# Attention and two expert layers on one core: the first gated feature block as plain products, and other buffers for the weights of the last ones

### Which function is being tuned?

```python
# attention, per head: causal softmax mixed with a memory read
out = g * (phi(q) @ M_prev) / norm + (1 - g) * softmax(q @ k.T / 8) @ v
x = out.transpose(0, 2, 1, 3).reshape(1152, 512)
# gated layer: w1, w2 are 512x1024, w3 1024x1024, w_out 1024x512
a = x @ w1
b = x @ w2
x = ((a * b) @ w3) @ w_out
# experts, e = 0..3: w1[e] 512x1024, w2[e] 1024x512
p = domain_probs / (domain_probs.sum(-1) + 1e-9)
out = sum(p[:, e] * (relu(x @ w1[e]) @ w2[e]))
```

### Which lines change?

1. Block u = 0 of the gated features is no longer in `gated`. `plain(2)` and `plain(1)` take a and b of the two chunks directly, 24 matmuls of 128x384 each, ahead of `combined(0, 0)`. `gated` runs for u = 1 to 7.
2. All sums of x are made on VectorE (`both_parts`, `gated_sum`); GpSimd keeps the sums of the weights. The low parts of those are made in two halves.
3. The raw weights of block u go to buffer (u + 2) % 3. So the two stages are free after the blocks 5 and 6, and the first expert's first weights are loaded into them then, no longer after block 7. The first expert's second pair waits for fewer of the splits.
4. `probabilities()`, the shares of the experts, moves from between `combined(0, 2)` and `combined(0, 3)` to u = 4 on VectorE.
5. The fixed lists of the attention stage (loads and all four compute engines) have other orders; the operations in them are the same. Of these lists nothing is shown below, nor of the waits whose count only shifts by one.

```diff
...
+        def g_buffer(u):
+            return (u + 2) % 3
+        def raw_loads(u):
+            return 32 * ((u - 1) // 3 + 1)
         def g_s(u, i):
-            return [[t[:, i * 256 + c * P:i * 256 + (c + 1) * P] for c in range(2)] for t in (g_hi[u % 2], g_lo[u % 3])]
+            return [[t[:, i * 256 + c * P:i * 256 + (c + 1) * P] for c in range(2)] for t in (g_hi[u % 2], g_lo[g_buffer(u)])]
...
             def load_raw(u):
-                b = u % 3
-                if u == 0:
-                    sp.wait_ge(b0_done, FT)
-                elif u < 3:
-                    sp.wait_ge(ab_lo, (0, 6, 8)[u])
+                b = g_buffer(u)
+                if u == 1:
+                    sp.wait_ge(b1_done, 2)
+                elif u < 4:
+                    sp.wait_ge(ab_lo, (6, 8)[u - 2])
                 else:
-                    sp.wait_ge(g3_done, u - 2)
+                    sp.wait_ge(g3_done, u - 3)
                 for i, w in enumerate((moe_w1, moe_w2)):
                     sp.dma_start(g_raw[b][:, i * 512:(i + 1) * 512].rearrange("p (c n) -> p c n", c=CT),
                                  w[:, u * P:(u + 1) * P].rearrange("(c p) n -> p c n", p=P)).then_inc(ld_raw[b], 16)
-            for u in range(FT):
+            for u in (2, 3, 1, 4, 5, 6, 7):
                 load_raw(u)
-            sp.wait_ge(g3_done, FT)
...
+            for s in range(2):
+                sp.wait_ge(g3_done, 5 + s)
+                load_stage(s, moe2_w1[0, 2 * s * P:(2 * s + 1) * P, :])
             def expert_loads(e, more):
-                sp.wait_ge(a_lo, 14 * e + 6)
-                load_w1_pair(e, 1)
-                sp.wait_ge(a_lo, 14 * e + 13)
+                if isinstance(e, int) and e == 0:
+                    sp.wait_ge(a_sums, 4)
+                    sp.wait_ge(a_lo, 3)
+                    load_w1_pair(e, 1)
+                    sp.wait_ge(a_sums, 8)
+                    sp.wait_ge(a_lo, 10)
...
-            def both_parts(dst, j, n, made):
-                pool.tensor_tensor(as_half(dst, n), f(x_half(xt[0], j, n)), f(x_half(xt[1], j, n)), ALU.add)\
-                    .then_inc(made, 1)
-            def gated_sums():
-                pool.wait_ge(u_done, 2 * STEPS)
-                pool.wait_ge(x_hi, STEPS)
-                pool.wait_ge(x_lo, STEPS)
-                both_parts(G_X12, 0, 2, x12_made)
-                both_parts(G_X11, 0, 1, x11_made)
-                pool.wait_ge(x12_made, 1)
-                pool.wait_ge(x11_made, 1)
-                pool.tensor_tensor(GT1_32, as_half(G_X12, 2), as_half(G_X11, 2), ALU.subtract).then_inc(gt_sums, 1)
-                pool.wait_ge(x22_made, 1)
-                pool.wait_ge(gt_sums, 1)
-                pool.tensor_tensor(as_half(GT2_32, 2), as_half(G_X22, 2), GT1_32, ALU.subtract).then_inc(gt_sums, 1)
-            def gated_s(u):
-                raw = g_raw[u % 3]
+            def gated_s(u, k):
+                raw = g_raw[g_buffer(u)]
...
             def gated_s_lo(u):
-                pool.wait_ge(gs_hi, u + 1)
-                pool.tensor_tensor(g_lo[u % 3], g_raw[u % 3], f(g_hi[u % 2]), ALU.subtract).then_inc(gs_lo, 1)
-            gated_sums()
-            gated_s(0)
-            gated_s_lo(0)
-            gated_s(1)
+                pool.wait_ge(gs_hi, u)
+                pool.wait_ge(gs_sums, 8 if u == 1 else 4 * u)
+                for i in range(2):
+                    w = slice(i * 512, (i + 1) * 512)
+                    pool.tensor_tensor(g_lo[g_buffer(u)][:, w], g_raw[g_buffer(u)][:, w], f(g_hi[u % 2][:, w]),
+                                       ALU.subtract).then_inc(gs_lo, 1)
...
             gated_s_lo(1)
-            gated_s(2)
-            for u in range(2, FT):
+            gated_s_lo(2)
...
+            for u in range(3, FT):
                 gated_s_lo(u)
                 if u + 1 < FT:
-                    gated_s(u + 1)
+                    gated_s(u + 1, u)
...
-            def gated_t_hi():
-                act.wait_ge(gt_sums, 1)
-                act.wait_ge(x12_made, 1)
-                copy(GT1[0], GT1_32).then_inc(gt_hi, 1)
-            def gated_t23_hi():
-                act.wait_ge(gt3_made, 1)
-                copy(GT2[0], GT2_32).then_inc(gt_hi, 1)
-                copy(GT3[0], GT3_32).then_inc(gt_hi, 1)
-            def gated_t4_hi():
-                act.wait_ge(gt4_made, 1)
-                act.wait_ge(ab_lo, AHEAD)
-                copy(GT4[0], GT4_32).then_inc(gt_hi, 1)
+            def plain_copy(t):
+                act.wait_ge(a1_done, 3 - t)
+                copy(gu2[t % 2], ps[:, 8 - 2 * t, 0:NC]).then_inc(a1_copied, 1)
+            def gated_t_hi(i):
+                act.wait_ge(gt_sums, (1, 3, 3, 4)[i])
+                t, t32 = ((GT1, GT1_32), (GT2, GT2_32), (GT3, GT3_32), (GT4, GT4_32))[i]
+                copy(t[0], t32).then_inc(gt_hi, 1)
...
             def ab2_part(u):
                 act.wait_ge(ab2_made, u + 1)
+                if u == 0:
+                    act.wait_ge(x2_done, CT)
...
-            gated_t_hi()
+            plain_copy(2)
+            gated_t_hi(0)
+            plain_copy(1)
+            ab1_part(0)
...
-            gated_t23_hi()
+            for i in range(1, 4):
+                gated_t_hi(i)
+            gated_s_hi(1)
...
-            gated_t4_hi()
-            gated_s_hi(0)
+            gated_s_hi(2)
...
-            for u in range(FT):
+            for u in range(1, FT):
                 gated_copy(u)
-                if u == 0:
-                    gated_s_hi(1)
-                else:
+                if u > 1:
                     ab1_part(u - 1)
                     if u + 1 < FT:
                         gated_s_hi(u + 1)
-                    ab2_part(u - 1)
+                ab2_part(u - 1)
...
+            def plain_ab1():
+                dve.wait_ge(b1_done, 2)
+                dve.wait_ge(a1_copied, 2)
+                dve.tensor_tensor(gc21, ps[:, 7, 0:NC], gu2[1], ALU.mult).then_inc(ab1_made, 1)
+            def plain_ab2():
+                dve.wait_ge(b1_done, 1)
+                dve.wait_ge(a1_copied, 1)
+                dve.tensor_tensor(gu2[0], ps[:, 5, 0:NC], gu2[0], ALU.mult).then_inc(ab2_made, 1)
+            def both_parts(dst, j, n):
                 dve.tensor_tensor(as_half(dst, n), f(x_half(xt[0], j, n)), f(x_half(xt[1], j, n)), ALU.add)\
-                    .then_inc(made, 1)
-            def gated_raw():
-                dve.wait_ge(u_done, 2 * STEPS)
-                dve.wait_ge(x_hi, STEPS)
-                dve.wait_ge(x_lo, STEPS)
-                both_parts(G_X22, 1, 2, x22_made)
-                dve.wait_ge(ab_lo, AHEAD)
-                both_parts(G_X21, 1, 1, x21_made)
-                dve.wait_ge(gt_sums, 2)
-                dve.tensor_tensor(GT3_32, G_X22, G_X12, ALU.subtract).then_inc(gt3_made, 1)
-                dve.wait_ge(x21_made, 1)
-                dve.tensor_tensor(GT4_32, GT2_32, G_X21, ALU.subtract).then_inc(gt4_made, 1)
+                    .then_inc(x_made, 1)
...
+            def gated_sum(i):
+                if i == 0:
+                    dve.wait_ge(b1_done, 1)
+                    dve.wait_ge(x_made, 2)
+                    s = dve.tensor_tensor(GT1_32, as_half(G_X12, 2), as_half(G_X11, 2), ALU.subtract)
+                elif i == 1:
+                    dve.wait_ge(x_made, 3)
+                    dve.wait_ge(gt_sums, 1)
+                    s = dve.tensor_tensor(as_half(GT2_32, 2), as_half(G_X22, 2), GT1_32, ALU.subtract)
+                elif i == 2:
+                    dve.wait_ge(gt_sums, 2)
+                    s = dve.tensor_tensor(GT3_32, G_X22, G_X12, ALU.subtract)
+                else:
+                    dve.wait_ge(x_made, 4)
+                    dve.wait_ge(gt_sums, 2)
+                    s = dve.tensor_tensor(GT4_32, GT2_32, G_X21, ALU.subtract)
+                s.then_inc(gt_sums, 1)
             def gated_t_lo(i):
                 dve.wait_ge(gt_hi, i + 1)
-                if i == 0:
-                    dve.wait_ge(gt_sums, 2)
-                elif i == 1:
-                    dve.wait_ge(gt4_made, 1)
+                dve.wait_ge(gt_sums, (2, 4, 3, 4)[i])
...
+            dve.wait_ge(u_done, 2 * STEPS)
+            dve.wait_ge(x_hi, STEPS)
+            dve.wait_ge(x_lo, STEPS)
+            both_parts(G_X12, 0, 2)
+            both_parts(G_X11, 0, 1)
+            both_parts(G_X22, 1, 2)
+            plain_ab2()
+            gated_sum(0)
+            gated_sum(1)
+            gated_sum(2)
+            plain_ab1()
+            ab1_rest(0)
+            dve.wait_ge(ab_lo, AHEAD)
+            both_parts(G_X21, 1, 1)
+            gated_sum(3)
             gated_t_lo(0)
...
-            gated_t_lo(1)
-            gated_t_lo(2)
+            for i in range(1, 4):
+                gated_t_lo(i)
...
-            gated_t_lo(3)
...
-            for u in range(FT):
-                second_sum(u)
-                if u:
+            for u in range(1, FT):
+                if u == 4:
+                    probabilities()
```

(156 more changed lines are left out.)

233 lines of the change are left out of this document (73 added, 160 removed).

### What did one profiled run look like?

One profiled execution on the slowest core, in us unless ns is written; L12 is line 12 of the kernel. 1 busy time (PEld: TensorE's weight loads), 2 busy tenths in 40 slices (PEclk: granted clock), 3 DMA queues, 4 the chain that ended last, 5 costly groups with the idle time before them and its releaser, 6 DMA issues.

```text
span 717.1 us, 11199 instructions
## 1 busy us (share of the span) xinstructions
PE 696.1 (97%) x4246; PEld 630.1 (88%) x4246; DVE 438.4 (61%) x755; ACT 280.3 (39%) x613; POOL 297.9 (42%) x320
## 2 busy tenths in 40 slices
PE   7999999899998999998999999999999999999998
PEld 5788887788897999997989989899899898998986
DVE  4666676776758788759664675346655265661532
ACT  5656667576633442235522334112433034240210
POOL 3666777766836867246450333101422004340000
PEclk8999999999998999999999999999999999999999
DMA  7622414222003022031110013100122001111002
GB/s 232 169 71 56 133 41 115 89 57 56 19 1 89 1 65 82 5 114 58 61 58 1 1 60 117 58 0 0 58 88 88 0 0 58 59 58 44 16 0 73
DMA packets 52790, 42.20 MB, mean 59 GB/s; under 512 B 33168, under 2 KB 42384, under 8 KB 52752
## 3 DMA queue, kind: packets, MB, share of 16 engines
q1 hardware_dynamic: 51120, 40.37, 18.6%
q10 hardware_dynamic: 1632, 1.34, 0.6%
HBM read 39.34 MB, written 2.36 MB: 58 GB/s over the span
## 4 chain that ended last, share of the span: by engine, by line
PE 87%; DVE 4%; DMA 3%; POOL 2%; SPq 2%; ACT 2%; issue 1%; POOLq 0%; ACTq 0%
PE ps L1894 27%; PE ps L1855 25%; PE ps L1779 8%; PE ps L1577 6%; PE ps L1587 4%; PE ps L1696 3%; PE ps L1643 3%; PE ps L1669 3%; PE ps L1768 3%; PE ps L1527 1%; DVE ht_lo L1165 1%; PE ps L1684 1%; DMA stage<-in_moe_w_dram 1%; PE ps L1652 1%; PE ps L1565 1%; DMA beta_sb<-in_beta_dram 1%
## 5 line engine op out<-in xcount | busy, mean ns | idle before, releaser
L1894 PE MATMUL ps<-ht_lo,ht_hi 128*128 128x512 f32 x288 | 112.2, 390 | 0.0
L1894 PE MATMUL ps<-ht_hi,ht_lo 128*128 128x512 f32 x288 | 112.2, 390 | 0.0
L1894 PE MATMUL ps<-ht_hi 128*128 128x512 f32 x288 | 112.0, 389 | 0.0
L800 POOL TENSOR_TENSOR wb_hi_too<-stage 128x512 f32<-128x512 f32 x8 | 10.4, 1298 | 174.8 <-PE ps L1855 124.7
L825 POOL TENSOR_TENSOR ht_lo<-stage,ht_hi 128x1024 fp32r<-128x1024 f32 x16 | 38.5, 2406 | 69.4 <-ACT ht_hi L891 69.4
L1483 DVE SCALAR_TENSOR_TENSOR acc<-ps,dpe,acc 128x512 f32<-128x512 f32 x27 | 20.2, 750 | 76.7 <-PE ps L1894 76.7
L891 ACT ACTIVATE ht_lo_too<-ps 128x256 f32<-128x256 f32 (+1 forms) x32 | 13.2, 413 | 135.1 <-PE ps L1855 135.1
L1855 PE MATMUL ps<-xt_hi,wa_hi 128*128 128x256 f32 (+1 forms) x256 | 61.8, 297 | 2.5 <-issue 2.1
L1894 PEld LDWEIGHTS ps<-ht_hi 128*128 128x128 f32 x288 | 54.1, 188 | 11.3
L1453 DVE SCALAR_TENSOR_TENSOR ht_lo<-ht_lo_too,ht_hi 128x256 fp32r<-128x256 f32 (+1 forms) x96 | 53.2, 581 | 17.5 <-ACT ht_hi L1134 16.3
L1894 PEld LDWEIGHTS ps<-ht_hi,ht_lo 128*128 128x128 f32 x288 | 54.1, 188 | 10.8
(11 more groups left out here) (274 smaller groups left out, 1944.7 us busy)
## 6 DMA issues: line engine op xcount, KB each, us to landing
stage<-in_moe_w_dram SPq DMA_DIRECT2D x39, 512.0 KB, 3.7
stage<-in_moe_w_dram SPq DMA_DIRECT2D x10, 256.0 KB, 3.2
q_sb<-in_q_dram SPq DMA_DIRECT2D x16, 128.0 KB, 2.4
wa_lo_too<-in_moe_w_dram SPq DMA_DIRECT2D x4, 512.0 KB, 4.8
v_sb<-in_v_dram SPq DMA_DIRECT2D x16, 128.0 KB, 2.5
wb_lo_too<-in_moe_w_dram SPq DMA_DIRECT2D x4, 512.0 KB, 4.2
out_dram<-acc SPq DMA_DIRECT2D x8, 256.0 KB, 2.0
k_sb<-in_k_dram SPq DMA_DIRECT2D x14, 128.0 KB, 2.3
```

The source lines that it names most:

```text
L1894: i_ = pe.matmul(ps[:, 4 + m % 4, :], ht[x][:, at:at + P], x2b[y][:, ff * 512:(ff + 1) * 512], start=i == 0 and (x, y) == PASSES[0], stop= ...
```

### What were the times without the change?

| | |
|---|---|
| time, median of 3 | 719.38 us (718.33 to 720.09) |
| the profiled execution | 718.91 us, span 717.1 us |
| mean granted clock of TensorE | 0.987 of full speed |
| TensorE matmul busy | 696.1 us (97%) |
| VectorE busy | 438.4 us (61%) |
| GpSimd busy | 297.9 us (42%) |
| ScalarE busy | 280.3 us (39%) |
| chain that ended last | 87% TensorE, 4% VectorE, 3% DMA |

### Faster or slower?

New time over old: 0.984, so faster.

The kernel after takes 707.46 us (median of 4, 707.02 to 708.30), the one before on the same chip 718.96 us. The ratio is 0.984, 95% interval 0.9823 to 0.9857: 11.5 us less. The traces have spans of 717.1 and 705.3 us. The first boundary of the table is the first matmul behind the last `b_piece`: of `combined(0, 0)` before, of `plain(2)` after.

What follows compares the result with a forecast made beforehand. TensorE was taken as the bound, busy 696.1 of 717.1 us, leaving its idle and low-clock time to win. 719.4 - 5.6 (first combined product) - 2.4 (experts' start) = 711.4 us, range 707.5 to 716.0.

Steps and rivals of the forecast that it cites:

- two places: Start of the first combined product, 5.6 us saved, and the stretches ahead of the experts, 2.4 us saved.
- The main cause: At the first combined product's start, 48 plain matmuls fill TensorE's wait for VectorE's low parts: 6.6 us saved before the discount.
- discount of 1.0 us for late sums of x: Before the first gated products: VectorE now finishes sums of x late, taking 1.0 us off the 6.6 us saved.
- the cover and the quicker low parts: First combined product: 48 plain matmuls (8.3 us) fill the gap; VectorE's low parts get shorter without GpSimd's x sums, no size.
- The experts' start: Ahead of the experts: first weights load before the last gated product, chain starts over 4 us sooner, 2.4 of 3.0 us saved.
- The failed step: Attention stage: its reordered lists count as nothing, plus or minus 2 us.
- The strongest rival: First gated products wait 8 us for VectorE's serial x sums (about 16 us), clock falls again: 721 us; slower had 0.03.

### Why the prediction named the right places and came out too small

The prediction was 711.4 us, 707.5 to 716.0, and it forecast faster. It took 8.0 us from two places; measured were 11.5 us (707.46 us), and the traces differ by 11.8 us. The mechanism of both places was right; the sum lacked one place and had the second too small.

**The main cause: TensorE no longer waits at the start of the first combined product. Right.** This stretch, from the first matmul behind the attention stage to the end of the last gated product, went from 83.8 to 77.8 us: 6.0 of the 11.8 us. In the kernel before, TensorE waited for low parts of a * b three times within the product's first 12 matmuls, behind the sixth, the ninth and the twelfth. It was busy 1.79 of 3 us, then its granted clock fell from 1.00 to 0.50, the lower of its two levels, and the 96 matmuls took 23.8 us (219.39 to 243.23 us). In the kernel after, 48 plain matmuls of a and b (8.62 us) run there instead of 42 gated ones later, and the 96 matmuls take 16.64 us at a clock of 1.00. The prediction had 7.6 us lost, less 1.0 for six more matmuls: 6.6. Its 7.6 was too much: it counted from 219.2 us to the recorded end of the last matmul (24.2 us in all), and from start to start 7.2 us were lost.

**Its discount of 1.0 us for late sums of x was wrong.** The gated products start with no wait in the kernel after. That 5.6 us came so near to 6.0 is in part luck: a loss counted 0.4 us too large stood against a discount of 1.0 us for a wait that did not come. The wait exists where nothing covers the sums: with the sums of x moved to VectorE and nothing else changed, TensorE was busy only 1.52 of 3 us at the start of the gated products.

**What closes the gap: two parts, each enough.** The prediction named both, the cover and the quicker low parts. With only the sums moved off GpSimd, the gap and the low clock were gone, but part of the gain went back in the gated stretch, and the kernel took 715.57 us against 719.45 us. With the plain products in front and two of GpSimd's four sums back on it, the kernel took 707.72 us, the same as the whole change within what can be measured. So in the kernel after the plain products are enough to cover slow low parts, and they also give VectorE time for the sums. The plain products with every sum on GpSimd were not tried.

**The experts' start: right in its mechanism, too small.** It was forecast at 2.4 us, with 3.0 us of idle time seen ahead of the experts and 0.6 us of that left out without a reason. From the last gated product to the end the traces have 413.9 us before and 410.2 us after, 3.7 us. With the first expert's loads at their old moments, the kernel took 711.78 us, 4.3 us more than the kernel after. The change won 3.1 us ahead of the experts' first matmul and 0.6 us behind it: from that matmul (at 337.9 us before, not at about 337) to the end it is 379.2 us before and 378.6 after. Idle time also counts too little: a matmul of 128x384 is recorded 0.33 us long while one starts every 0.17 us, so part of each gap is hidden under the record of the matmul ahead of it. The reason given was only part of the cause. With only the first pair of weights loaded as late as before, the kernel took 709.12 us, 1.7 us more than the kernel after (-0.5 to 3.5 by the interval of the ratio), and 1.7 us more in this stretch of the traces too; this is what the new buffers allow. The rest, by difference, is the earlier request for the second pair, which stood in the diff and not in the sum.

**The failed step: the attention stage's new lists, counted as nothing, plus or minus 2 us, without a reason.** In the traces the first matmul behind that stage moved from 219.4 to 217.4 us, 2.0 us. With the old lists in the kernel after the median was 709.19 us, 1.7 us more (1.2 us by the ratios, whose intervals overlap); with the new lists alone in the kernel before it was 1.1 us less (0.1 to 2.0). The place shows in both pairs of traces: from 129 to 135 us TensorE is busy 3.31 us with the old lists and about 5.0 with the new. Over the next 6 us the mean granted clock is 0.72 or 0.53 with the old lists and 1.00 with the new. The Trainium skill, TensorE: Matmul & The Clock Gate, Part 1: The HAM clock gate, says that an idle array is clocked down; the traces agree, with 0.72 and 0.53 behind the long wait and 1.00 behind the short one. That wait, 2.2 us for a low part of VectorE, is TensorE's longest single one in the trace of before, and the prediction could have named it; with the new lists alone it is 0.5 us at this place and 1.1 us at another, 15 us earlier. Which of the five lists moves it was not tested.

Together the missed parts of the traces are 2.0 us from the lists, 1.3 us from the experts' start (3.7 against 2.4) and 0.4 us from the first combined product's stretch (6.0 against 5.6): 3.7 us, the difference between 8.0 and the traces' 11.8 up to rounding. In the times the forecast is 3.9 us too high, of which 0.4 is the kernel before, which measured 718.96 and not 719.4 us. The range reached just as far down, so the median falls 0.04 us below it. That it fell on this side of the bound is chance, as the four times of the kernel after spread from 707.02 to 708.30 us; that the sum was 3.5 us short is not.

**The other side.** The strongest rival had the gated products wait 8 us for VectorE's series of sums and the time end at 721 us. In the trace after, they wait for nothing: VectorE's eight sums of x take 9.2 us, and the last low part of the sums is ready at 239.2 us, 3.3 us before the first gated matmul.

### What carries over to other kernels?

A wait of TensorE is worth its idle time and the slower matmuls behind it; both are read from count and time (96 matmuls in 23.8 us, where the pace at the full clock gives 16.6). Do not trim such a loss by a guess: a discount needs a row as much as a gain does. And where a diff reorders long lists, look up the largest wait in that stage and ask whether the new order moves it, before writing "nothing, plus or minus".

Two parts of one change can each remove the same wait; only a kernel with one part alone tells whether the other pays.

### What did the runs show of the hardware?

A VectorE operation that reads two tensors of SBUF (the low part of a * b, 128x384) took 0.5 us alone and 1.8 to 1.9 us while GpSimd worked on SBUF tensors, mostly on sums of 128x768 that took 2.0 us each. VectorE's product of a PSUM tile and an SBUF tile of the same size took 0.51 us beside the same GpSimd work. The Trainium skill, SBUF — State Buffer, section SBUF: two separate sides, says that a VectorE operation with two SBUF inputs and a GpSimd operation that reads SBUF exclude each other from a shared pair of ports: whichever starts first holds it for its whole instruction. The traces agree, with 1.9 us against 0.5, and with the operation that reads only one SBUF input left at 0.51.
